# The opening of a fused attention and two-layer feed-forward kernel: order of scores, operand splits, distances and the first weight matrix

## The chip, the cores and the metric

The kernel runs on one core of a Trainium2 chip. The metric is the device time of one execution in microseconds; lower is better. The engines are PE (matrix multiplication), DVE (vector), ACT (scalar), POOL (GpSimd) and SP, which here only issues transfers. Each engine runs its own list of instructions in order; semaphores tie the lists together.

## What is computed

Attention with a few global keys and a short local window and a linear bias by distance, then two feed-forward layers. Cut to what matters here:

```python
# q, k, v: 2 batches, 8 heads, 768 positions, 64 dims; n_global = 8, n_local = 96
scores = q @ k.T / sqrt(64)
rel = pos[:, None] - pos[None, :]
is_global = pos[None, :] < n_global
is_local = (rel >= 0) & (rel < n_local)
dist = where(is_global & ~is_local, n_local, abs(rel))
scores = where(is_global | is_local, scores - slope[h] * dist, -1e9)
x = softmax(scores) @ v                       # 1536 tokens x 512
h = x @ w_in                                  # 512 -> 1024
solu = h * softmax(h)
y = layer_norm(solu) * g_ln @ w_out           # 1024 -> 512
yn = y / rms(y) * rms_g
out = (silu(yn @ w_gate) * (yn @ w_val)) @ w_down   # 512 -> 1536 -> 512
```

Products keep fp32 accuracy by parts: each operand is rounded to a high part and a low rest ("split"), and up to three products of the parts are summed.

## The kernel before

Stage one runs over 12 tiles of 128 tokens: attention, w_in, the gated normalisation and w_out. Stage two runs the second layer over blocks of w_gate, w_val and w_down. Before stage one comes a set-up; the change touches the set-up and the first three tiles.

A tile has four pairs of heads; pair n = 4 x tile + p. Every engine walks positions (t, p), t from -1 to 10: at position (t, p) the attention of tile t + 1 is at pair n = 4(t + 1) + p, while the w_in layer works on tile t. The steps of a pair are: `load_qk` (SP, one slot of `qk_raw` per p, reused when the split of the pair before it is done), `round_qk` (ACT writes `qk_hi`, of which there are two buffers, so that round_qk(n) waits for the scores of pair n - 2), `split_qk` (DVE takes the difference, L1155 and L1156), `score_pair` (PE, four products into `scores`), `take_logits` (DVE adds `bias` and finds the maximum, L1175), `exp_pair` (ACT, L738), `turn_pair` (PE transposes the probabilities, L1576), `copy_turned` (ACT, L748) and `mix_pair` (PE, with `v_in`). Behind pair 3 of a tile come `invert_sums` (DVE), `turn_recip` (PE), `copy_recip` (ACT) and `normalise_x` (DVE, L1193); SP's `finish_x` passes the tile on, ACT's `round_x` and DVE's `split_x` (L1198) split it, and PE's `ffn_in` multiplies it with w_in: two column halves n, each of four blocks k. `exp_hidden` (ACT, L767) follows.

In the set-up POOL writes relative positions and key numbers; DVE makes of them two 128 x 232 distance matrices in eight steps each (`start_distance`, `finish_distance`, L1037 to L1057): number 0 for the first tile of a batch, number 1 for the others. Number 0 is made around the first split, number 1 at position (-1, 0). DVE makes the biases of two heads (`set_bias`), POOL those of the other six (L677) and all eight of number 1 (L690). `find_general` tests whether n_global and n_local fit the fast path; every engine waits for its result (`general_known`) and branches.

w_in and w_out arrive in four transfers of 1 MB through two `staging` buffers, are rounded by ACT in halves (`round_block` at the positions in `round_1`) and split by DVE (`split_block`, L415 and L419), except w_in's second column half, which POOL splits (L695).

PE's list for t = -1 at one position, and the look-ahead of the others:

```python
turn_pair(n, p); score_pair(n + 1, (p + 1) % pairs); mix_pair(a, 1 - even, p)   # PE, t < 0
round_qk(n + 2, (p + 2) % pairs); copy_turned(n, p); exp_pair(n + 1, ...)       # ACT
take_logits(n + 1, ...); split_qk(n + 2, (p + 2) % pairs)                       # DVE
```

For t >= 0 PE already starts a position with score_pair(n + 1).

Of the kernel before, what the change touches and what calls it, by code (L numbers as in the profile page):

```python
# [27 lines left out]
P = 128  # L28
# [14 lines left out]
def fused_kernel(nc, qk_pairs, v_windows, n_global, n_local,  # L43
# [59 lines left out]
    with whole:  # L103
# [29 lines left out]
        with ExitStack() as one:  # L133
# [38 lines left out]
            with ExitStack() as early:  # L172
                rel_i = sbuf(early, "rel_i", [P, 2, WIN], I32)
                key_i = sbuf(early, "key_i", [P, 2, WIN], I32)
# [3 lines left out]
            dist, part = (gated[:, i * 2 * WIN:(i + 1) * 2 * WIN].rearrange("p (v n) -> p v n", v=2)  # L178
                          for i in range(2))
            rel, keep = (y_out[:].rearrange("p i n -> p (i n)")[:, i * 2 * WIN:(i + 1) * 2 * WIN]  # L180
                         .rearrange("p (v n) -> p v n", v=2) for i in range(2))
# [167 lines left out]
        def is_tile(t):  # L349
            return 0 <= t < tiles  # L350
# [25 lines left out]
        def wait_split(engine, c):  # L376

            if c == 1:
                engine.wait_ge(w_in1_split, 2)
            else:  # L380
                engine.wait_ge(w_split, 2 if c == 0 else 2 * c)

        def load_block(sp, c):
            if c >= 2:
                wait_split(sp, c - 2)
            sp.dma_start(staging[:, c % 2], source[plan[c]]).then_inc(staged[c % 2], 16)
# [8 lines left out]
        def round_block(act, c, half):  # L395
            gain = gain_of(*plan[c])
            hi, _, raw, ks = half_block(c, half)
            if half == 0:
                act.wait_ge(staged[c % 2], 16 * (c // 2 + 1))
# [79 lines left out]
        def _(sp):  # L479
# [100 lines left out]
            def one_tile(t, even):  # L580
                a = t + AHEAD
                for p in range(pairs):
                    first = t == 0
                    if first and p == 0:
                        finish_x(t, general)
                    if is_tile(a + 1) and not (t < 0 and p < 2):
                        load_qk(a + 1, p)
                    if p == 1 and is_tile(t) and not first:
                        finish_x(t, general)
                if t < 0:  # L590
                    load_block(sp, 1)
# [4 lines left out]
                if t < 1:  # L596
                    load_block(sp, t + 3)
# [20 lines left out]
        def _(pool):  # L618
# [7 lines left out]
            pool.iota(rel_i[:], pattern=[[0, 2], [-1, WIN]], base=WIN - P, channel_multiplier=1).then_inc(iota_done, 1)  # L626
            pool.memset(key_i[:], FAR).then_inc(iota_done, 1)
            pool.wait_ge(iota_done, 3)
            pool.memset(rel_i[:, 0, 0:WIN - P], -1).then_inc(iota_done, 1)
            pool.memset(rel_i[:, 1, 0:GLOBAL], FAR).then_inc(iota_done, 1)  # L630
            pool.iota(key_i[:, 0, WIN - P:], pattern=[[1, P]], base=0, channel_multiplier=0).then_inc(iota_done, 1)
            pool.iota(key_i[:, 1, 0:GLOBAL], pattern=[[1, GLOBAL]], base=0, channel_multiplier=0).then_inc(iota_done, 1)
# [42 lines left out]
            for h in range(2, heads):  # L675
                slope = 2.0 ** (-8.0 * (h + 1) / heads)
                pool.tensor_scalar(bias[:, 0, h, :], dist[:, 0], -slope / S_SCALE, None, ALU.mult  # L677
                                   ).then_inc(bias_rest, 1)
# [8 lines left out]
            pool.wait_ge(dist_done, 2)  # L687
# [4 lines left out]
            for half in range(2):  # L692
                hi, lo, raw, _ = half_block(1, half)
# [1200 lines left out]
```

## Time and profile before

| | |
|---|---|
| median of 3 runs | 562.22 us (561.65 to 562.44) |
| profiled execution | 561.54 us, of which the span of the profile is 559.4 us |
| first w_in matmul of tiles 0, 1, 2, 3 | 33.30, 57.19, 77.97, 96.57 us |
| PE busy | 523.5 us, 94% of the span |
| DVE, ACT, POOL busy | 440.4, 294.6, 107.7 us |

The median is compared; the rows below belong to the one profiled execution. A row of the timeline gives the start and the length of an instruction (or a run of like ones), its line and tiles, and in brackets how long its engine had been idle and what ended that.

### The profile page before, as it was taken

Reading aid. Unit: us, or ns where it says so; the run is one execution under the profiler, and the core shown is the slowest. Engines: PE = TensorE matmul, PEld = TensorE weight load, DVE = VectorE, ACT = ScalarE, POOL = GpSimd, SP = SyncE. Lnnn points to the kernel's source line nnn. Section 1 sums busy time; section 2 is a strip of 40 time slices with the busy share of each in tenths; the row PEclk is TensorE's granted clock in tenths of the full one; section 3 lists DMA queues with packets and bytes.
Section 4 is the critical chain, followed back from the end, with each engine's and each line's share of the span. In section 5 each row is a group of like instructions: output and inputs, shape, how many; then the busy total and the mean of one; then the engine's idle time right before and its main releaser. Section 6 shows DMA issues by size and latency. Waiting matters only on the chain.

```text
span 559.4 us, 10244 instructions
## 1 busy us (share of the span) xinstructions
PE 523.5 (94%) x3481; PEld 460.7 (82%) x3481; DVE 440.4 (79%) x955; ACT 294.6 (53%) x649; POOL 107.7 (19%) x192
## 2 busy tenths in 40 slices
PE   1775999999999999999999999999999999999997
PEld 1654778888778788877899999999999999999996
DVE  5778989888979987877879857877877787786666
ACT  3667666778787788767756531412432332141221
POOL 4530221041211131324423130030002004000000
PEclk9999899999999999999999999999999999999999
DMA  8666443465444354101030011021021002100013
GB/s 214 184 189 190 113 110 105 132 196 136 139 133 123 89 159 119 39 1 38 1 114 1 12 66 38 1 77 39 1 75 37 0 3 72 37 0 2 26 51 149
DMA packets 23715, 44.93 MB, mean 80 GB/s; under 512 B 2812, under 2 KB 8968, under 8 KB 23672
## 3 DMA queue, kind: packets, MB, share of 16 engines
q1 hardware_dynamic: 23360, 44.38, 26.7%
q8 instruction: 23, 0.38, 0.3%
q14 instruction: 20, 0.16, 0.1%
q10 hardware_dynamic: 312, 0.01, 0.0%
HBM read 39.13 MB, written 5.24 MB: 79 GB/s over the span
## 4 chain that ended last, share of the span: by engine, by line
PE 67%; DVE 18%; ACT 6%; issue 4%; POOL 2%; DMA 1%; ACTq 0%; DVEq 0%; SPq 0%
PE hidden L468 8%; PE hidden L469 8%; PE hidden L470 8%; PE scores_b L470 3%; PE scores_a L470 3%; PE scores_a L469 3%; PE scores_b L469 3%; PE scores_a L468 3%; PE scores_b L468 3%; PE turned L468 3%; PE turned L469 3%; PE turned L470 3%; PE turned L1576 2%; PE y_acc L468 2%; PE y_acc L470 2%
## 5 line engine op out<-in xcount | busy, mean ns | idle before, releaser
L860 ACT ACTIVATE acts<-gate 128x512 fp32r<-128x512 f32 x36 | 22.8, 632 | 117.7 <-DVE gate L1361 110.6
L469 PE MATMUL hidden<-down_lo,acts 128*128 128x512 f32 x144 | 56.6, 393 | 0.0
L470 PE MATMUL hidden<-down_hi,acts 128*128 128x512 f32 x144 | 56.5, 392 | 0.0
L468 PE MATMUL hidden<-down_hi,acts 128*128 128x512 f32 x144 | 56.3, 391 | 0.0
L1378 DVE TENSOR_TENSOR out_acc<-hidden,out_acc 128x512 f32<-128x512 f32 x60 | 41.4, 690 | 12.2 <-PE hidden L470 10.5
L748 ACT ACTIVATE probs_t<-turned 116x512 f32<-116x512 f32 x48 | 28.6, 596 | 40.9 <-PE turned L1576 40.8
L738 ACT ACTIVATE probs<-logits,neg_max 128x232 f32<-128x232 f32 x96 | 45.8, 483 | 5.6 <-DVE neg_max L1175 5.6
L468 PE MATMUL hidden<-in_hi,xt_hi 128*128 128x512 f32 x96 | 42.6, 444 | 5.6 <-DVE xt_lo L1198 3.0
L468 PE MATMUL scores_a<-yt_hi,w_hi 128*128 128x256 f32 x144 | 40.9, 284 | 0.0
L468 PE MATMUL turned<-yt_hi,w_hi 128*128 128x256 f32 x144 | 40.8, 284 | 0.0
L468 PE MATMUL scores_b<-yt_hi,w_hi 128*128 128x256 f32 x144 | 40.8, 283 | 0.0
L469 PE MATMUL scores_b<-yt_lo,w_hi 128*128 128x256 f32 x144 | 40.7, 283 | 0.0
L469 PE MATMUL scores_a<-yt_lo,w_hi 128*128 128x256 f32 x144 | 40.7, 283 | 0.0
L470 PE MATMUL scores_b<-yt_hi,w_lo 128*128 128x256 f32 x144 | 40.7, 283 | 0.0
L470 PE MATMUL scores_a<-yt_hi,w_lo 128*128 128x256 f32 x144 | 40.7, 283 | 0.0
L469 PE MATMUL turned<-yt_lo,w_hi 128*128 128x256 f32 x144 | 40.7, 283 | 0.0
L470 PE MATMUL turned<-yt_hi,w_lo 128*128 128x256 f32 x144 | 40.5, 281 | 0.0
L728 ACT ACTIVATE qk_hi<-qk_raw 128x720 fp32r<-128x720 f32 x48 | 38.3, 799 | 3.5 <-DMA qk_raw<-qk_pairs 2.7
L468 PE MATMUL y_acc<-out_hi,ln_hi 128*128 128x512 f32 x96 | 39.8, 414 | 0.0
L470 PE MATMUL hidden<-in_hi,xt_lo 128*128 128x512 f32 x96 | 38.9, 405 | 0.0
L469 PE MATMUL hidden<-in_lo,xt_hi 128*128 128x512 f32 x96 | 38.9, 405 | 0.0
L1576 PE MATMUL turned<-ident,probs 128*116 128x128 f32 x192 | 31.4, 289 | 7.1 <-ACT probs L738 7.1
(184 smaller groups left out, 1585.6 us busy)
## 6 DMA issues: line engine op xcount, KB each, us to landing
qk_raw<-qk_pairs SPq DMA_DIRECT2D x96, 180.0 KB, 3.2
v_in<-v_windows SPq DMA_DIRECT2D x12, 448.0 KB
w_raw<-w_gate SPq DMA_DIRECT2D x6, 512.0 KB, 3.7
w_raw<-w_val SPq DMA_DIRECT2D x6, 512.0 KB, 4.7
down_raw<-w_down SPq DMA_DIRECT2D x6, 512.0 KB, 3.6
out<-out_acc SPq DMA_DIRECT2D x12, 256.0 KB, 2.0
staging<-w_in SPq DMA_DIRECT2D x2, 1024.0 KB, 7.8
staging<-w_out SPq DMA_DIRECT2D x2, 1024.0 KB, 6.4
```

The source lines that it names most:

```text
L468: pe.matmul(acc, hi, other_hi, start=first, stop=False)
L469: pe.matmul(acc, hi, other_lo, start=False, stop=False)
L470: return pe.matmul(acc, lo, other_hi, start=False, stop=last)
L728: nc.scalar.activation(qk_hi[:, p % 2], qk_raw[:, p], ACT.Copy).then_inc(qk_rounded, 1)
L738: nc.scalar.activation(probs[:, p % 2, h], logits[:, 2 * (p % 2) + h], ACT.Exp, bias=neg_max[:, even, head:head + 1], scale=-1.0, accum_ou ...
L748: nc.scalar.activation(probs_t[:, p], turned[0:HALF, :], ACT.Copy).then_inc(probs_t_ready, 1)
L860: nc.scalar.activation(act_hi[:, half].rearrange("p f n -> p (f n)"), gate[:, half], ACT.Copy).then_inc(act_rounded, 1)
L1378: nc.vector.tensor_tensor(out_acc[:, 4 * b + i], o_ps[i % 2], out_acc[:, 4 * b + i], ALU.add).then_inc(out_added, 1)
L1576: ins = pe.transpose(turned[0:HALF, at:at + P], probs[:, p % 2, h, half * HALF:(half + 1) * HALF], ident[:])
```

## The change

The scores of the next pair go in front of the turn of the present one at t = -1, with the mix of a pair one position later and that of pair 3 behind `turn_recip`. Rounding and splitting of queries and keys runs three pairs ahead instead of two until t = 1 (one extra pair in the set-up, none at (2, 0)). Distances are made by maxima of a relative position (POOL sets the future to a huge value) and of a window test, in three to four steps, with the eight global keys apart; number 0 and its biases are made only for the 128 columns that the first tile uses. `find_general` comes first on DVE, and ACT branches ahead of the first exponential. The w transfers go in halves with a semaphore each, DVE splits all of w_in, PE waits by halves, and SP's order for t = -1 and 0 is written out.

```diff
-        staged = [sem("staged_even"), sem("staged_odd")]
-        w_in1_split = sem("w_in1_split")
+        staged = [[sem(f"staged_{name}_{half}") for half in range(2)] for name in ("even", "odd")]
...
+        def wait_split(engine, c, half=1):
+            engine.wait_ge(w_split, 2 * c + half + 1)
         def load_block(sp, c):
+            for half in range(2):
+                if c >= 2:
+                    wait_split(sp, c - 2, half)
+                load_half(sp, c, half)
+        def load_half(sp, c, half):
+            ks = slice(half * KJ // 2, (half + 1) * KJ // 2)
+            sp.dma_start(staging[:, c % 2, ks], source[plan[c]][:, ks]).then_inc(staged[c % 2][half], 16)
...
-        round_1 = {(-1, 1): [(0, 0)], (-1, 2): [(0, 1)], (0, 0): [(1, 0), (1, 1)],
+        round_1 = {(-1, 1): [(0, 0)], (-1, 3): [(0, 1)], (0, 0): [(1, 0), (1, 1)],
                    (0, 2): [(2, 0)], (0, 3): [(2, 1)], (1, 0): [(3, 0)], (1, 1): [(3, 1)]}
         split_1 = {divmod(pairs * t + p + 1, pairs): halves for (t, p), halves in round_1.items()}
-        del split_1[0, 1]
+        LEAD = 2
+        def next_split(t, p):
+            n = pairs * (t + AHEAD) + p
+            if t < LEAD:
+                return n + 3
+            return None if (t, p) == (LEAD, 0) else n + 2
...
@@ SP: set-up, then t = -1 and t = 0
-            load_block(sp, 0)
+            load_half(sp, 0, 0)
             load_qk(1, 0)
             load_qk(1, 1)
+            load_half(sp, 0, 1)
...
+                if t < 0:
+                    load_qk(1, 2)
+                    load_qk(1, 3)
+                    load_block(sp, 1)
+                    load_qk(2, 0)
+                    return
+                if t == 0:
+                    finish_x(t, general)
+                    load_qk(2, 1)
+                    load_block(sp, 2)
+                    load_qk(2, 2)
+                    load_qk(2, 3)
+                    load_v(1, 1)
+                    load_v(2, even)
+                    load_block(sp, 3)
+                    return
...
@@ POOL
+            pool.iota(rel_i[:], pattern=[[-1, WIN]], base=WIN - P, channel_multiplier=1).then_inc(iota_done, 1)
+            pool.iota(key_i[:], pattern=[[1, GLOBAL]], base=0, channel_multiplier=0).then_inc(iota_done, 1)
             pool.wait_ge(iota_done, 3)
+            pool.tensor_copy(rel[:], rel_i[:]).then_inc(iota_done, 1)
+            pool.wait_ge(iota_done, 4)
+            pool.affine_select(out=rel[:], in_=rel[:], compare_op=ALU.is_ge, fill=float(FAR), base=WIN - P,
+                               pattern=[[-1, WIN]], channel_multiplier=1).then_inc(iota_done, 1)
+            pool.memset(bias[:, 0, :, 0:WIN - P], -MASKED).then_inc(iota_done, 1)
...
-            for half in range(2):
-                hi, lo, raw, _ = half_block(1, half)
-                pool.wait_ge(w_rounded, 2 * 1 + half + 1)
-                pool.tensor_tensor(lo, raw, hi.bitcast(F32), ALU.subtract).then_inc(w_in1_split, 1)
...
@@ ACT
-                    round_qk(n + 2, (p + 2) % pairs)
+                    if next_split(t, p) is not None:
+                        round_qk(next_split(t, p), next_split(t, p) % pairs)
...
-                    if p == 3 and is_tile(a) and t < 0:
-                        copy_recip(a)
...
-                    if p == 3 and is_tile(a) and t >= 0:
+                    if p == 3 and is_tile(a):
                         copy_recip(a)
...
-            exp_pair(0, 0, 0)
             act.wait_ge(general_known, 1)
...
+            round_qk(2, 2)
+            exp_pair(0, 0, 0)
...
@@ DVE
+            def global_distance():
+                dve.wait_ge(iota_done, 6)
+                nc.vector.tensor_scalar(key_dist[:], key_i[:], bounds[:, 0:1], MASKED, ALU.is_ge, ALU.mult
+                                        ).then_inc(setup, 1)
+                dve.wait_ge(setup, 6)
+                nc.vector.tensor_scalar(key_dist[:], key_dist[:], bounds[:, 1:2], None, ALU.max).then_inc(setup, 1)
+            def local_distance(v):
+                at, here = (7, 9)[v], slice((WIN - P, GLOBAL)[v], WIN)
                 dve.wait_ge(setup, at)
+                nc.vector.tensor_scalar(far[:, here], rel[:, here], bounds[:, 1:2], MASKED, ALU.is_ge, ALU.mult
                                         ).then_inc(setup, 1)
+                dve.wait_ge(setup, at + 1)
+                ins = nc.vector.tensor_tensor(dist[:, v, here], rel[:, here], far[:, here], ALU.max)
+                if v == 0:
+                    ins.then_inc(setup, 1)
+                    dve.wait_ge(setup, at + 2)
+                    leading = dist[:, 0, WIN - P:WIN - P + GLOBAL]
+                    nc.vector.tensor_tensor(leading, leading, key_dist[:], ALU.min).then_inc(dist_done, 1)
+                else:
+                    ins.then_inc(dist_done, 1)
+                    nc.vector.tensor_copy(dist[:, 1, 0:GLOBAL], key_dist[:]).then_inc(dist_done, 1)
...
+                    if t == -AHEAD and p == 0:
+                        split_qk(n + 2, 2)
+                    if next_split(t, p) is not None:
+                        split_qk(next_split(t, p), next_split(t, p) % pairs)
...
-                        start_distance(1)
-                        finish_distance(1)
+                        local_distance(1)
...
-            start_distance(0)
+            find_general()
+            global_distance()
             split_qk(0, 0)
-            finish_distance(0)
+            local_distance(0)
             set_bias()
             take_logits(0, 0, 0)
-            find_general()
             split_qk(1, 1)
...
@@ PE
                 for k in ks:
+                    if t == 0 and k % 2 == 0:
+                        wait_split(pe, order["in", n], k // 2)
...
+                        score_pair(n + 1, (p + 1) % pairs)
                         turn_pair(n, p)
-                        score_pair(n + 1, (p + 1) % pairs)
-                        mix_pair(a, 1 - even, p)
+                        if p > 0:
+                            mix_pair(a, 1 - even, p - 1)
                         if p == 3:
                             turn_recip(a)
+                            mix_pair(a, 1 - even, p)
                         continue
```

## Rows read from the trace of the kernel before

**Rows 1.** The page, part 1: busy time of each engine.

```profile
PE 523.5 (94%) x3481; PEld 460.7 (82%) x3481; DVE 440.4 (79%) x955; ACT 294.6 (53%) x649; POOL 107.7 (19%) x192
```

**Rows 2.** Windows: stretch, busy us (instructions) by engine, TensorE clock, DMA share, GB/s.

```profile
8.00:16.00 8.00, 4.02 (x20) 3.32 (x20) 5.54 (x21) 3.25 (x10) 4.78 (x6) 1.00 1.04 287
...
52.00:55.60 3.60, 0.00 (x0) 0.00 (x0) 3.59 (x10) 3.20 (x9) 0.00 (x0) 0.67 0.12 38
...
55.60:60.30 4.70, 4.32 (x13) 3.35 (x14) 4.34 (x15) 1.94 (x4) 3.25 (x5) 0.52 0.29 78
...
240.00:400.00 160.00, 157.24 (x1071) 143.54 (x1070) 123.70 (x213) 77.19 (x151) 37.63 (x48) 1.00 0.11 34
```

**Rows 3.** Timeline to the first turn: start, duration (us), operation, [idle before].

```profile
7.17 0.63 DVE L1155 TENSOR_TENSOR k_lo<-qk_raw,qk_hi 128x464 fp32r<-128x464 f32 x1
...
7.82 0.42 DVE L1156 TENSOR_TENSOR qk_hi<-qk_raw,qk_hi 64x256 fp32r<-64x256 f32 x1
...
9.08 0.41 PE L1564 MATMUL scores_b<-k_lo,qk_hi 128*128 128x232 f32 x1
...
10.74 0.40 DVE L1175 CUSTOM_DVE_ANT_0 logits<-scores_a,bias 128x232 f32<-128x232 f32 x1 [0.15 <-DVE bias L1064]
...
11.76 0.24 DVE L1074 SCALAR_TENSOR_TENSOR general_i<-bounds,general_f 128x1 int32<-128x1 f32 x1
...
13.18 1.11 PE L1576 MATMUL turned<-ident,probs 128*116 128x128 f32 x4 [3.69 <-ACT probs L738]
```

**Rows 4.** Timeline, second distances to the logits of pair 4.

```profile
19.40 0.40 DVE L1057 TENSOR_TENSOR gated<-gated,y_out 128x232 f32<-128x232 f32 x1
...
19.88 7.42 POOL L690 TENSOR_SCALAR bias<-gated 128x232 f32<-128x232 f32 x8 [4.94 <-DVE gated L1057]
...
23.59 1.14 SPq L493 DMA_DIRECT2D v_in<-v_windows  x2
...
27.43 0.40 DVE L1175 CUSTOM_DVE_ANT_0 logits<-scores_a,bias 128x232 f32<-128x232 f32 x1 [0.78 <-PE scores_b L1564]
```

**Rows 5.** Timeline, end of tile 0's attention to its first matmul with w_in.

```profile
31.10 0.68 DVE L1193 TENSOR_TENSOR x<-mixed,x 128x512 f32<-128x512 f32 x1
...
33.30 0.80 PE L468 MATMUL hidden<-in_hi,xt_hi 128*128 128x512 f32 x1 [0.46 <-DVE xt_lo L1198]
```

**Rows 6.** Timeline around the split of the second half of w_in.

```profile
35.66 5.11 POOL L695 TENSOR_TENSOR in_lo<-staging,in_hi 128x1024 fp32r<-128x1024 f32 x2 [8.36 <-ACT in_hi L401]
...
37.38 1.18 DVE L1155 TENSOR_TENSOR k_lo<-qk_raw,qk_hi 128x464 fp32r<-128x464 f32 x1
...
38.58 2.48 DVE L1156 TENSOR_TENSOR qk_hi<-qk_raw,qk_hi 64x256 fp32r<-64x256 f32 x1
...
40.82 0.50 PE L468 MATMUL hidden<-in_hi,xt_hi 128*128 128x512 f32 x1 [2.28 <-POOL in_lo L695]
```

**Rows 7.** Timeline, exponential of tile 0 to the w_in matmuls of tile 2.

```profile
48.15 1.10 ACT L767 ACTIVATE gated<-hidden,h_neg 128x1024 f32<-128x1024 f32 x1
...
51.98 1.40 DVE L419 SCALAR_TENSOR_TENSOR out_lo<-staging,gain_cols,out_hi 128x512 fp32r<-128x512 f32 x2
...
55.66 0.56 PE L1563 MATMUL scores_a<-qk_hi 128*128 128x232 f32 x1 [4.05 <-DVE qk_hi L1156]
...
57.19 0.80 PE L468 MATMUL hidden<-in_hi,xt_hi 128*128 128x512 f32 x1 [0.33 <-DVE xt_lo L1198]
...
77.97 0.50 PE L468 MATMUL hidden<-in_hi,xt_hi 128*128 128x512 f32 x1 [0.59 <-DVE xt_lo L1198]
```

**Rows 8.** Groups by form, 0 to 60 us: busy us, mean ns, idle before.

```profile
L728 ACT ACTIVATE qk_hi<-qk_raw 128x720 fp32r<-128x720 f32 x12 | 9.5, 793 | 3.5 <-DMA qk_raw<-qk_pairs 2.7 <-issue 0.8
...
L738 ACT ACTIVATE probs<-logits,neg_max 128x232 f32<-128x232 f32 x20 | 9.5, 478 | 5.6 <-DVE neg_max L1175 5.6
...
L748 ACT ACTIVATE probs_t<-turned 116x512 f32<-116x512 f32 x9 | 5.3, 588 | 6.3 <-PE turned L1576 6.3
...
L415 DVE TENSOR_TENSOR in_lo<-staging,in_hi 128x1024 fp32r<-128x1024 f32 x2 | 2.5, 1226 | 0.1
```

More of the change, by code:

```diff
@@ L172, in fused_kernel @@
             with ExitStack() as early:
-                rel_i = sbuf(early, "rel_i", [P, 2, WIN], I32)
-                key_i = sbuf(early, "key_i", [P, 2, WIN], I32)
+                rel_i = sbuf(early, "rel_i", [P, WIN], I32)
+                key_i = sbuf(early, "key_i", [P, GLOBAL], I32)
+                rel = sbuf(early, "rel", [P, WIN])
+                far = sbuf(early, "far", [P, WIN])
+                key_dist = sbuf(early, "key_dist", [P, GLOBAL])
             ln_hi = sbuf(one, "ln_hi", [P, K1, P], F32R)
             ln_lo = sbuf(one, "ln_lo", [P, K1, P], F32R)
[L178 to L181, printed above, removed]
+            dist = gated[:, 0:2 * WIN].rearrange("p (v n) -> p v n", v=2)
             h_max = sbuf(one, "h_max", [P, 2])
@@ L581, in one_tile @@
                 a = t + AHEAD
+                if t < 0:
[14 more added lines that the diff above has]
+                    return
                 for p in range(pairs):
-                    first = t == 0
-                    if first and p == 0:
+                    if is_tile(a + 1):
+                        load_qk(a + 1, p)
+                    if p == 1:
                         finish_x(t, general)
[L586 to L591, printed above, removed]
                 if is_tile(a + 1):
@@ L685, in _ @@
                           ).then_inc(gen_iota, 1)
-            pool.wait_ge(dist_done, 2)
+            pool.wait_ge(dist_done, 3)
             for h in range(heads):
@@ L1028, in _, with find_general @@
                                            in1=bounds_f[:, :, 0], op0=ALU.mult, op1=ALU.add).then_inc(setup, 1)
-            DIST_STEPS = 7
-            DISTANCE = (3, 12)
-            def start_distance(v):
-                at = DISTANCE[v]
-                dve.wait_ge(iota_done, 7)
+            def find_general():
+                dve.wait_ge(setup, 3)
+                nc.vector.tensor_scalar(general_f[:], bounds[:, 0:1], float(GLOBAL), None, ALU.is_gt).then_inc(setup, 1)
+                dve.wait_ge(setup, 4)
+                nc.vector.scalar_tensor_tensor(out=general_f[:], in0=bounds[:, 1:2], scalar=float(PREV + 1),
+                                               in1=general_f[:], op0=ALU.is_gt, op1=ALU.max).then_inc(setup, 1)
+                dve.wait_ge(setup, 5)
+                nc.vector.scalar_tensor_tensor(out=general_i[:], in0=bounds[:, 1:2], scalar=1.0,
+                                               in1=general_f[:], op0=ALU.is_lt, op1=ALU.max).then_inc(general_known, 1)
@@ L1035, in start_distance @@
                 dve.wait_ge(setup, at)
-                nc.vector.tensor_scalar(part[:, v], key_i[:, v], bounds[:, 0:1], None, ALU.is_lt).then_inc(setup, 1)
-                nc.vector.tensor_scalar(keep[:, v], rel_i[:, v], 0.0, None, ALU.is_ge).then_inc(setup, 1)
-                dve.wait_ge(setup, at + 2)
-                nc.vector.tensor_scalar(dist[:, v], part[:, v], -MASKED, MASKED, ALU.mult, ALU.add
+                nc.vector.tensor_scalar(far[:, here], rel[:, here], bounds[:, 1:2], MASKED, ALU.is_ge, ALU.mult
@@ L1620, in ffn_in @@
                     pe.wait_ge(ln_steps, LN_STEPS * (t - 1) + 2)
-                if 0 in ks and t == 0:
-                    wait_split(pe, order["in", n])
                 for k in ks:
+                    if t == 0 and k % 2 == 0:
+                        wait_split(pe, order["in", n], k // 2)
                     ins = product(pe, hidden[:, n], xt_hi[:, even, k], xt_lo[:, even, k],
@@ L1648, in ffn_out @@
                         pe.wait_ge(ln_split, N1 * t + n + 1)
-                        if t == 0:
-                            wait_split(pe, order["out", n])
+                    if t == 0 and k % 2 == 0:
+                        wait_split(pe, order["out", n], k % KJ // 2)
                     if k == 0 and (t >= 1):
```

48 lines of the change are left out of this document (4 added, 44 removed).

## The prediction, made before the changed kernel was run

> **What bounds the kernel now.** The page comes first: PE is busy for 94% of the span [rows 1]. The windows show where: from 240 to 400 us PE works 157.24 of 160 us at the full granted clock [rows 2]. Between 77.97, where tile 2's w_in work begins, and 96.57, where tile 3's does, PE waits hardly 1 us. So what is won before 78 us passes through to the end, and no more than the opening can be won. The timeline of the opening shows a chain of waits in four places. Pair 4's logits, at 27.43, start when POOL has finished eight biases of number 1, which ran for 7.42 us from 19.88, as soon as DVE had made the second distances (19.40 + 0.40) [rows 4]. The first w_in product of tile 0 comes at 33.30 [rows 5]. Its second column half waits 2.28 us for POOL's split, until 40.82 [rows 6]. From the exponential at 48.15 on DVE has a queue (split of w_out 51.98, then tile 1's x, logits, splits) that PE waits for: 4.05 us before 55.66 and again before 57.19 [rows 7].
>
> **The change part by part.** Prices: round 0.79, one exponential 0.48 (a pair 1.0 with its read-out), copy of a turn 0.59 [rows 8]; a split 1.07 (7.17 to 8.24), a pair of scores 1.25 (8.24 to 9.49), logits of a pair 0.7, four turns 1.1 [rows 3]. I lay the new order on these, each step starting when its engine and its operands are free.
>
> *Set-up.* `find_general`, now first on DVE, is three one-column steps of about 0.2 (the last 0.24 [rows 3]); two eight-column steps follow. Together about 1.0, in place of the four wide steps that stood in front of the first split, which therefore starts at about 7.0. POOL's preparation (iota, copy, select, memset) is not in the trace in this form; six steps at no more than 7.42 / 8 = 0.93 each [rows 4] take 5.6 at the most and need only the identity matrix in front, so DVE, which reads them first at about 6.5, hides nearly all of it; what ends later costs its lateness in full. Behind the split, number 0 takes three steps and two biases on 128 columns. A 232-column step with two inputs takes 0.40 [rows 4], a one-column step 0.24; I take 0.2 to 0.3 for each and 1.2 for five, bounds 1.0 and 2.0. So logits of pair 0 start at 9.4 instead of 10.74 [rows 3]. The branch cost PE 1.2 us behind `general_known` (11.76 + 0.24 to 13.18 [rows 3]); now the test is known before 7 us, and each branch (0 to 1.2 us) is taken while its engine waits for the first logits or the second split. DVE's own comes behind split 1; it is hidden by the scores of pair 1 (1.25), and costs up to 1.2 if it isn't.
>
> *Pairs 0 to 3.* Logits 0 end at 10.1, split 1 at 11.25, scores 1 at 12.5, in front of turn 0. ACT meanwhile rounds pair 2 (9.35 to 10.15), which delays the first exponential by 0.4, hidden, since turn 0 now waits behind scores 1. Logits 1 end at 13.3; splits 2 and 3 stand in front of the distances and end at 15.4 (3 is rounded 12.55 to 13.35). Number 1 is now two wide steps of at most 0.40 [rows 4] and an eight-column copy, 0.9 in place of eight wide steps, so it ends at 16.3 instead of 19.80. POOL's 7.42 us then end at 23.8, and pair 4's logits start at 23.85 instead of 27.43: **3.6 us early**; bounds 2.6 (wide prices and a branch in sight) and 4.0. Everything else that they need is there: scores 2 at 14.4, 3 at 17.2, 4 at 20.0 to 21.2, behind the mixes.
>
> Beside POOL's in_lo, two DVE steps took 1.18 and 2.48 us instead of 0.63 and 0.42 [rows 3, 6], so POOL and DVE can slow one another. POOL's eight biases run in the new order beside the splits of pairs 4 and 5 and of a quarter of w_in. The 7.42 us of before already hold two pairs' splits and most of such a quarter, and I keep them. The Trainium skill (GPSIMD Engine Reference, Key points) says that GpSimd shares its SBUF interfaces with VectorE and contends with steps that have two SBUF inputs; by that rule the splits, which are closer together now, would stretch the biases further, and if that were one more split, 1.07, the sum would be 3.5 instead of 4.6.
>
> *End of tile 0's attention.* `turn_recip` follows the inverted sums as before, but mix 3 now stands behind it, and scores 5 behind mix 3, so that `take_logits` of pair 5, which DVE runs ahead of `split_x`, waits. In my order: inverted sums 25.4, recip turned 26.5, mix 3 27.4, x 27.45 to 28.1, scores 5 28.6, logits 5 29.4, split_x 30.1. The first w_in product starts at 30.1 instead of 33.30 [rows 5]: the stretch from logits 4 grew from 5.87 to 6.3, **0.4 lost**; bounds 0 and 1.0.
>
> *Second half of w_in.* DVE now splits it: two more steps of 1.23 [rows 8], while the 2.6 us by which POOL's work stretched DVE's steps at 37.38 and 38.58 [rows 6] go. PE needs only the first quarter before it starts. Split 7 ends at 31.2, the second quarter of w_in's first half at 32.4, logits 6 at 34.2, split 8 at 35.3 and the third quarter at 36.5: the product of 40.82 starts at 36.55. The stretch shrinks from 7.52 to 6.4, **1.1 won**; bounds 0.4 (PE slow for longer: a 512-column product took 0.80 at 33.30 and 0.50 at 40.82 [rows 5, 6]) and 1.3.
>
> *To tile 1.* From there ACT's chain turn 6, copy, exponential, first w_out part, round 10, `exp_hidden` has the same steps as before and ends at 44.0 instead of 48.15, 0.1 lost. DVE's queue to `split_x` of tile 1 is also the same, with split 11 in the place of split 10; so the w_in work of tile 1 starts at 53.0 instead of 57.19. The wait of 4.05 us for split 10 [rows 7] goes, but logits 9, further back in the same queue, are late next, and it gains nothing by itself: 0, bounds -0.3 and +0.3.
>
> *Tile 1.* Position (2, 0) has no split; DVE reaches tile 2's `split_x` 1.07 earlier. PE waited 0.59 there [rows 7]; I take **0.4**, bounds 0 and 0.8.
>
> The transfers: the queue is full early (287 GB/s from 8 to 16 us [rows 2]). With 0.52 MB of w_in instead of 1.05 in front of pair 4's keys, each need has 0.7 us or more to spare by that rate. The extra issues on SP (four halves at about 0.57, as 1.14 for two [rows 4]) lie in waits of that queue.
>
> Sum: 3.6 - 0.4 + 1.1 - 0.1 + 0 + 0.4 = 4.6. The profiled execution took 561.54, so the changed one would take 556.9; the median of the runs is 0.68 above that execution, and on it the forecast is 562.2 - 4.6 = 557.6.
>
> **The rivals.**
>
> *The clock is kept.* The granted clock averages 0.67 over 52.0 to 55.6, while PE is idle, and 0.52 over 55.6 to 60.3: 2.4 GHz fell to 1.2, and tile 1's first w_in products ran at half speed [rows 2]. PE's 4.32 busy us there would be about 2.2 at 2.4 GHz. In my order the idle time there is 3.0 us, then scores, then 1.8 us. If the clock stays, up to 2.1 us more are won; DVE is nearly as full (4.34 of 4.7), and I count 1.2 of it: 556.4. Against it: PE idles for longer in sum, and the clock fell inside the old gap, so I give this 0.15. The Trainium skill (TensorE: Matmul & The Clock Gate, HAM oscillation) says that the gate closes again when the array has idled; the trace agrees, and by that rule the forecast's 557.6 stands.
>
> *The opening yields half.* The number 1 distances or DVE's splits in front of them come late (round 3 waits for scores 1, which wait for split 1; any branch or wide step on that chain counts in full), and the clock rises later. Then term one is 2.6, term two -1.0, term three 0.5: with -0.1 about 2 us, 560.2. 0.18.
>
> *Nothing comes through.* The quarters of w_in on DVE (2.45) are on the path and the old stretch of 2.6 us was no contention: with half of term one lost too, 1.8 - 0.4 + 1.1 - 2.6 = -0.1: 562.3. 0.06.
>
> *Slower: the values of tile 1 come late.* `load_v(1, 1)` was issued at 23.59 [rows 4], 20 us ahead of its need. Now it stands behind `finish_x(0)` (28.3), three loads of keys and both halves of the next w block, whose second waits for the split that ends at 32.4. It is issued at about 35.3, with 1.72 MB to move after 32.4, 6.2 us at 287 GB/s [rows 2]: landing between 38.6 and 41.5. Tile 1's mix wants it at 43.8, so only 2.3 us are spare. Every us beyond that is one us of PE: a landing after 48.4 (43.8 and the 4.6 won) makes the kernel slower, one at 50 gives 563.8. The rate speaks against it: 0.07.
>
> **How the numbers follow.** Forecast as worked out (3 to 5.5 us won) 0.54, clock kept 0.15, half 0.18, nothing 0.06, slower 0.07. A change within 0.2%, 1.1 us, is about what a measurement of this kernel can't tell from none. Faster: 0.54 + 0.15 + 0.18 = 0.87; same 0.06; slower 0.07. The range leaves out the last two and the tips: from 555.9 (the clock kept and the good bounds of terms one and three) to 560.3 (the half case). The likeliest case alone spans 556.7 to 559.2.
>
> **What would show it.** Right: the logits of pair 4 near 23.9, released by POOL's biases that start near 16.3; the first w_in product near 30.1, the second half's near 36.6 without a POOL row in front; tile 1's near 53, tile 2's 4.6 us before 77.97, and 18.6 us per tile from there. POOL has no in_lo rows, and no DVE split is over 1.3 us. Wrong: pair 4's logits released by something else than POOL; a wait of the mix for `v_in`; a wait of PE for w_split at the third quarter that is longer than 2 us; a granted clock that stays at 1.00 through 45 to 55, or is low in another tile.

## The result, and the profile after

The changed kernel takes 558.09 us (median of 4 runs, 557.13 to 558.40) against 561.93 us (4 runs) for the kernel before: ratio 0.9924, 95% interval 0.9909 to 0.9940; the medians differ by 3.8 us. In a later set of runs on one chip it was 557.40 us (6 runs, 556.60 to 558.08) against 562.37, ratio 0.9905, 0.9888 to 0.9923. The profiled execution of the first set took 558.40 us with a span of 556.3, against 559.4 in [rows 1], 3.1 less.

The page, part 1, of the changed kernel:

```profile
PE 523.1 (94%) x3481; PEld 460.9 (83%) x3481; DVE 437.4 (79%) x949; ACT 294.8 (53%) x649; POOL 101.2 (18%) x189
```

POOL lost its 5.1 us of w_in, and its six biases of number 0, now on 128 columns, take 1.5 us less. DVE took over that split and has shorter distances; PE and ACT did the same work. The timeline of the changed kernel, with the rows that answer to [rows 3 to 7]:

```profile
6.37 0.16 DVE L1048 SCALAR_TENSOR_TENSOR general_i<-bounds,general_f 128x1 int32<-128x1 f32 x1
...
9.41 0.40 DVE L1182 CUSTOM_DVE_ANT_0 logits<-scores_a,bias 128x232 f32<-128x232 f32 x1 [0.16 <-DVE bias L1081]
...
12.18 1.05 PE L1585 MATMUL turned<-ident,probs 128*116 128x128 f32 x4
...
16.20 7.41 POOL L706 TENSOR_SCALAR bias<-gated 128x232 f32<-128x232 f32 x8 [3.90 <-DVE gated L1074]
...
19.64 0.28 PE L1573 MATMUL scores_a<-k_lo,qk_hi 128*128 128x232 f32 x1
...
23.74 0.40 DVE L1182 CUSTOM_DVE_ANT_0 logits<-scores_a,bias 128x232 f32<-128x232 f32 x1 [1.65 <-issue]
...
25.31 1.11 PE L1621 MATMUL turned_x<-ident,recip_wide 128*128 128x128 f32 x4 [2.98 <-DVE recip_wide L1194]
...
30.03 0.80 PE L473 MATMUL hidden<-in_hi,xt_hi 128*128 128x512 f32 x1 [0.57 <-DVE xt_lo L1205]
...
34.89 0.63 PE L473 MATMUL hidden<-in_hi,xt_hi 128*128 128x512 f32 x1
...
35.10 1.72 SPq L498 DMA_DIRECT2D v_in<-v_windows  x4
...
37.12 0.50 PE L473 MATMUL hidden<-in_hi,xt_hi 128*128 128x512 f32 x1 [0.66 <-DVE in_lo L414]
...
44.45 1.10 ACT L779 ACTIVATE gated<-hidden,h_neg 128x1024 f32<-128x1024 f32 x1
...
50.73 0.35 PE L1572 MATMUL scores_a<-qk_hi 128*128 128x232 f32 x1 [2.83 <-DVE neg_max L1182]
...
53.48 0.80 PE L473 MATMUL hidden<-in_hi,xt_hi 128*128 128x512 f32 x1 [2.03 <-DVE xt_lo L1205]
...
74.82 0.50 PE L473 MATMUL hidden<-in_hi,xt_hi 128*128 128x512 f32 x1
```

The test is known at 6.5 instead of 12.0, logits 0 start at 9.41 instead of 10.74, and the turn at 12.18 stands behind scores 1. POOL's eight biases start at 16.20 instead of 19.88, last as long as before (7.41 against 7.42), and release pair 4's logits at 23.74 (DVE had been idle for 1.65 us; that it waited for POOL is shown by an experiment below). The product of w_in's second half at 37.12 now waits 0.66 us for DVE's split, not for POOL. At 50.73 PE has been idle for 2.83 us, for logits 9 and no longer for split 10, as before 55.66 in [rows 7], and `split_x` ends the wait before 53.48.

The windows of the changed kernel (columns as in [rows 2]; the clock stands before the last two):

```profile
24.00:32.00 8.00, 6.12 (x25) 4.67 (x26) 6.16 (x18) 6.24 (x15) 0.00 (x0) 0.58 0.50 129
32.00:36.00 4.00, 4.00 (x15) 3.28 (x14) 2.18 (x8) 1.80 (x3) 0.00 (x0) 0.57 0.92 263
51.00:54.00 3.00, 0.97 (x5) 0.76 (x5) 2.85 (x9) 2.83 (x7) 1.07 (x1) 0.75 0.60 172
54.00:57.00 3.00, 3.00 (x11) 2.33 (x9) 2.37 (x8) 0.00 (x0) 2.46 (x6) 0.50 0.80 230
57.00:60.00 3.00, 3.00 (x13) 2.48 (x12) 2.14 (x3) 2.70 (x7) 0.00 (x0) 0.61 0.44 126
240.00:400.00 160.00, 157.87 (x1078) 144.78 (x1079) 124.86 (x214) 76.25 (x147) 37.59 (x48) 1.00 0.10 34
```

From 240 to 400 us nothing has changed. The granted clock is low from 25.2 to 35.5 us and again from 52.5 to 59.4, in front of and in tile 1. The same column reads 1.00 over 24 to 36 us in the kernel before, but its products say otherwise:

```profile
35.60 0.63 PE L470 MATMUL hidden<-in_hi,xt_lo 128*128 128x512 f32 x1
...
36.54 0.40 PE L468 MATMUL hidden<-in_hi,xt_hi 128*128 128x512 f32 x1
```

A product on 512 columns took 0.63 us there until 35.60 and 0.40 from 36.54 on. In the changed kernel it takes 0.63 at 34.89, where the granted clock is low. So in the kernel before, PE ran at the pace of 1.2 GHz until about 36 us, and the column's 1.00 ahead of that is not borne out; the same holds for the first windows of every run here, and for 8 to 16 us in [rows 2]. What is new is that PE reached the higher pace early (scores take 0.28 us each at 19.64, and 0.41 in [rows 3]) and lost it again at 25.2, after standing idle since 22.33. Against the kernel before, the low clock from 25 to 35.5 us is therefore no loss; it is a gain that did not last.

| first w_in product of | before | after | gained |
|---|---|---|---|
| (logits of pair 4) | 27.43 | 23.74 | 3.69 |
| tile 0 | 33.30 | 30.03 | 3.27 |
| tile 0, second half | 40.82 | 37.12 | 3.70 |
| tile 1 | 57.19 | 53.48 | 3.71 |
| tile 2 | 77.97 | 74.82 | 3.15 |

Tile 3 follows 18.6 us later in both (96.57 and 93.42).

### The profile page after: what moved, and what is told of

It reads as the page before. It is cut to its first block, busy times and chain, and to the rows that moved or that the text cites. A ratio compares the mean times of both kernels' runs of the same rounds, so it can differ in the third digit from the quotient of the medians.

```text
span 556.3 us, 10240 instructions
## 1 busy us (share of the span) xinstructions
PE 523.1 (94%) x3481; PEld 460.9 (83%) x3481; DVE 437.4 (79%) x949; ACT 294.8 (53%) x649; POOL 101.2 (18%) x189
## 3 DMA queue, kind: packets, MB, share of 16 engines
q1 hardware_dynamic: 23424, 44.38, 27.6%
## 4 chain that ended last, share of the span: by engine, by line
PE 72%; DVE 16%; ACT 6%; issue 4%; POOL 1%; DMA 1%; ACTq 0%; DVEq 0%; SPq 0%
PE hidden L473 9%; PE hidden L474 8%; PE hidden L475 8%; PE scores_b L475 3%; PE scores_a L475 3%; PE scores_b L474 3%; PE scores_a L474 3%; PE scores_a L473 3%; PE scores_b L473 3%; PE turned L473 3%; PE turned L474 3%; PE turned L475 3%; PE mixed L1600 2%; PE y_acc L473 2%; PE y_acc L475 2%
## 5 line engine op out<-in xcount | busy, mean ns | idle before, releaser
L760 ACT ACTIVATE probs_t<-turned 116x512 f32<-116x512 f32 x48 | 28.6, 596 | 38.3 <-PE turned L1585 38.2
L475 PE MATMUL y_acc<-out_hi,ln_lo 128*128 128x512 f32 x96 | 37.7, 393 | 0.0
```

What stands on the lines that cost most here:

```text
L475: return pe.matmul(acc, lo, other_hi, start=False, stop=last)
L760: nc.scalar.activation(probs_t[:, p], turned[0:HALF, :], ACT.Copy).then_inc(probs_t_ready, 1)
```

## The experiments

All are edits of the changed kernel. Each has a ratio to the kernel before, measured beside it; the changed kernel's two ratios are 0.9924 and 0.9905.

**The changed kernel once more.**

> The changed kernel once more, as the yardstick for the runs beside it. Both theories: about 558.1 us, ratio to before 0.993. Theory A (the part of the forecast that did not come, about 0.8 us at the median and 1.5 us in the profiled execution, went to the TensorE clock): the low clock lies in two stretches, from the gap before the recip of tile 0 (25 to 35 us) and from the gap before tile 1's scores (52.5 to 59), and where these stretches shift between executions, the time shifts by up to 1 us with them. Theory B (DVE's new splits of w_in are late): no shift of the clock needed; the wait of PE before the second half of w_in (0.66 us at 37.12) is there each time.

557.40 us, ratio 0.9905. Its profiled execution had a span of 554.5, 1.8 less than the other, with the same instructions. Timeline and windows of this second execution:

```profile
28.61 0.40 DVE L1182 CUSTOM_DVE_ANT_0 logits<-scores_a,bias 128x232 f32<-128x232 f32 x1 [0.36 <-PE scores_b L1573]
...
36.07 0.50 PE L473 MATMUL hidden<-in_hi,xt_hi 128*128 128x512 f32 x1 [1.73 <-DVE in_lo L414]
...
52.45 0.80 PE L473 MATMUL hidden<-in_hi,xt_hi 128*128 128x512 f32 x1 [1.57 <-DVE xt_lo L1205]
...
73.14 0.50 PE L473 MATMUL hidden<-in_hi,xt_hi 128*128 128x512 f32 x1
```

```profile
24.00:32.00 8.00, 5.89 (x30) 4.62 (x30) 6.22 (x18) 6.28 (x15) 0.00 (x0) 0.79 0.47 119
32.00:36.00 4.00, 2.19 (x11) 1.54 (x10) 3.13 (x9) 3.18 (x8) 0.00 (x0) 1.00 0.91 257
51.00:54.00 3.00, 1.55 (x4) 1.27 (x5) 2.90 (x11) 1.80 (x3) 1.89 (x3) 0.50 0.86 241
54.00:57.00 3.00, 3.00 (x12) 2.46 (x11) 2.37 (x8) 0.73 (x2) 1.64 (x4) 0.64 0.57 162
57.00:60.00 3.00, 3.00 (x20) 2.56 (x19) 2.29 (x7) 3.00 (x8) 0.00 (x0) 1.00 0.33 102
```

Both executions are alike to 28.6 us (logits of pair 5 at 28.61 and 28.65). Then the first stays at the low clock until 35.5, this one only until 28.9: over 32 to 36 the granted clock is 1.00 against 0.57. The second half's product starts at 36.07 instead of 37.12, although PE waits 1.73 us for DVE here instead of 0.66; tile 1 starts 1.03 earlier, tile 2 1.68 earlier. The shift of theory A is shown: it is there without an edit, and it has the size of what was missed. Over the ten recorded executions the three with a mean granted clock of 0.991 took 556.60 to 557.45 us, the other seven (0.982 to 0.988) 557.13 to 558.40. That the clock is the whole of what was missed is not shown: the runs below that keep it move the time by less than its spread.

**w_in's second half split by POOL again.**

```diff
-            engine.wait_ge(w_split, 2 * c + half + 1)
+            if c == 1:
+                engine.wait_ge(w_in1_split, half + 1)
+            else:
+                engine.wait_ge(w_split, 2 * max(c - 1, 0) + half + 1)
...
+        del split_1[0, 1]
...
+            for half in range(2):
+                hi, lo, raw, _ = half_block(1, half)
+                pool.wait_ge(w_rounded, 2 * 1 + half + 1)
+                pool.tensor_tensor(lo, raw, hi.bitcast(F32), ALU.subtract).then_inc(w_in1_split, 1)
```

(The `del` takes that half from DVE's list.)

> The changed kernel with the split of w_in's second column half back on POOL (by halves, PE waits by halves as now). The forecast's step: DVE steps beside POOL stretch by about 2.6 us against 2.4 us of work saved, so that the products of the second half start about as now (36.5 to 37.5 us) and the time is the same or up to 1 us more (558.1 to 559.1). Theory B: DVE is relieved of 2.36 us and PE's wait of 0.66 us goes, so tile 1 starts 0.6 us earlier, 557.5. If POOL is the slow one after all (two steps of 2.4 to 2.75 us behind the rounding at 32.0): the second quarter comes at 37.2 and nothing waits for it.

556.64 us (5 runs, 555.00 to 557.07), ratio 0.9882, 0.9862 to 0.9902: no slower, perhaps 0.8 us faster than the changed kernel (the intervals overlap). Timeline of this run:

```profile
32.14 4.75 POOL L716 TENSOR_TENSOR in_lo<-staging,in_hi 128x1024 fp32r<-128x1024 f32 x2 [8.52 <-ACT in_hi L404]
...
34.74 2.64 DVE L1171 TENSOR_TENSOR k_lo<-qk_raw,qk_hi 128x464 fp32r<-128x464 f32 x1 [0.17 <-ACT qk_hi L749]
...
35.73 0.48 PE L478 MATMUL hidden<-in_hi,xt_hi 128*128 128x512 f32 x1
```

POOL's two steps do stretch a DVE step (2.64 instead of 0.64, 2.0 us against 2.36 of work saved), but PE no longer waits: the second half's product starts at 35.73, 0.34 earlier than in the better of the two executions of the changed kernel, though the clock was low until 34.4. That DVE splits this half is not what the change won by. What the two kernels share is the wait by halves: POOL's second step ends at 36.89 here, 1.16 us behind the product, while the kernel before waited for both steps (35.66 + 5.11 = 40.77, product at 40.82 [rows 6]). No run put the wait for both back. Theory B's wait is real and small.

**Turn in front of the scores again.**

```diff
+                        turn_pair(n, p)
                         score_pair(n + 1, (p + 1) % pairs)
-                        turn_pair(n, p)
```

> The changed kernel with the turn of a pair in front of the next pair's scores again at t = -1, all else kept. Forecast's theory: scores 1 wait for the first exponential and start at 12.1 instead of 11.2, the distances number 1 end about 1 us later (17.2), POOL's biases and with them pair 4's logits start at 24.8 or, if the chain of four pairs is then the longer one, at 25.3 instead of 23.7: 1.0 to 1.6 us slower than the changed kernel, 559.1 to 559.7. Rival (only the shorter distances and the early test matter; the order is hidden behind POOL's biases): the same as the changed kernel, 558.1.

559.80 us (6 runs), ratio 0.9943, 0.9925 to 0.9962: 2.4 us slower than the changed kernel in the same set. Timeline:

```profile
11.13 1.11 PE L1585 MATMUL turned<-ident,probs 128*116 128x128 f32 x4 [1.90 <-ACT probs L750]
...
16.89 7.03 POOL L706 TENSOR_SCALAR bias<-gated 128x232 f32<-128x232 f32 x8 [4.55 <-DVE gated L1074]
...
25.39 0.41 PE L1572 MATMUL scores_b<-qk_hi 128*128 128x232 f32 x1
...
26.06 0.40 DVE L1182 CUSTOM_DVE_ANT_0 logits<-scores_a,bias 128x232 f32<-128x232 f32 x1 [1.01 <-PE scores_b L1573]
```

POOL's biases end at 23.92, but pair 4's logits wait for their scores (1.01 us) until 26.06: the chain of four pairs, each with the turn in it, is the longer one. It had been expected at 25.3 and came 0.8 us later. Part of that is PE's pace, which the expectation left out: scores still take 0.41 us each at 25.39, 0.28 at 19.64 in the changed kernel. So the 2.4 us are the worth of the order together with the earlier rise of the clock that it brought; no run parts the two.

**Two pairs ahead throughout.**

```diff
-        LEAD = 2
+        LEAD = -2
...
-            round_qk(2, 2)
             exp_pair(0, 0, 0)
...
-                    if t == -AHEAD and p == 0:
-                        split_qk(n + 2, 2)
```

(with this value of LEAD every position rounds and splits pair n + 2.)

> The changed kernel with rounding and splitting of queries and keys two pairs ahead throughout, as before the change. My theory: the look-ahead by three wins nothing at tile 1, where logits 9 are late instead of split 10, and costs 1.07 us at the start, since split 3 stands in front of the distances number 1: without it they end near 15.1, pair 4's logits start near 22.7 instead of 23.7, and the kernel is 0.5 to 1.1 us faster than the changed one (557.0 to 557.6), unless PE's chain of pairs 1 to 4 is then the longer one (logits 4 at 23.7 again, same time). Rival (the wait of 4.05 us before 55.66 was for split 10, and taking it away is what won the time): tile 1 starts 1 us or more later against pair 4 than now, and the kernel is 0.5 to 1.5 us slower, 558.6 to 559.6.

555.44 us (4 runs, 554.90 to 555.79), ratio 0.9866, 0.9844 to 0.9887: 2.0 us faster than the changed kernel by the medians. Timeline:

```profile
15.12 7.46 POOL L706 TENSOR_SCALAR bias<-gated 128x232 f32<-128x232 f32 x8 [2.80 <-DVE gated L1073]
...
22.70 0.40 DVE L1181 CUSTOM_DVE_ANT_0 logits<-scores_a,bias 128x232 f32<-128x232 f32 x1 [0.78 <-issue]
...
49.99 0.37 PE L1569 MATMUL scores_a<-qk_hi 128*128 128x232 f32 x1 [2.73 <-DVE qk_hi L1162]
...
51.52 0.50 PE L473 MATMUL hidden<-in_hi,xt_hi 128*128 128x512 f32 x1 [0.82 <-DVE xt_lo L1204]
```

Without split 3 in front of them the distances let POOL start at 15.12 and pair 4's logits at 22.70, as expected to 0.1 us. PE waits for split 10 again (2.73 us), and tile 1 starts 16.37 us behind the second half's product of tile 0 (35.15), as in the changed kernel (53.48 - 37.12 = 16.36). So looking three pairs ahead moves that wait and wins nothing there, and it costs 1.04 at the start. The rival is out. Of the 2.0 us the rows show 1.0 at pair 4's logits and, against the second execution of the changed kernel, 0.9 at the second half and at tile 1 (36.07 and 52.45); against the first it is 2.0 there (37.12 and 53.48). The rest is within what the clock shifts.

**Own waits for the pairs of tile 1.**

```diff
-                if n == pairs:
-                    dve.wait_ge(bias_others, heads)
+                if pairs <= n < 2 * pairs:
+                    dve.wait_ge(bias_others, 2 * (p + 1))
```

> The changed kernel, but each pair of tile 1 waits only for its own two biases of POOL, not all eight before its first logits. If POOL's biases are what releases pair 4's logits (the forecast's first term), these start when DVE has finished the first quarter of w_in, at about 22.1 us instead of 23.74, the first w_in product near 28.4 instead of 30.0, and PE's gap in front of the recip shrinks from 3.0 us to about 1.4, so that the clock has less reason to fall there: 1.6 us faster than the changed kernel from the wait, up to 2.5 with the clock, 555 to 556. Rival (something else ends last there, the label of the profile being an inference): the logits stay at 23.7 and the time at 557.4 to 558.1.

554.22 us (4 runs, 554.03 to 555.61), ratio 0.9854, 0.9839 to 0.9869: 3.2 to 3.9 us faster than the changed kernel by the medians, 2.9 to 3.9 by the ratios. Timeline:

```profile
22.02 0.39 DVE L1182 CUSTOM_DVE_ANT_0 logits<-scores_a,bias 128x232 f32<-128x232 f32 x1
...
23.57 0.66 PE L1621 MATMUL turned_x<-ident,recip_wide 128*128 128x128 f32 x4 [1.24 <-DVE recip_wide L1194]
...
27.10 0.51 PE L473 MATMUL hidden<-in_hi,xt_hi 128*128 128x512 f32 x1 [1.21 <-DVE xt_lo L1205]
```

Pair 4's logits start behind DVE's own queue, without idle time, 1.7 us earlier; tile 0's first product comes 2.9 us earlier, more than the wait: PE's gap in front of the recip is 1.24 us instead of 2.98, the turn of the recip takes 0.66 us instead of 1.11, and the clock falls only at 34.6. This shows that POOL's eight biases were what released the logits, as the first term of the forecast had it.

**PE's gap before the recip filled.**

```diff
+                            fill(16)
                             turn_recip(a)
```

> The changed kernel with 16 needless transposes of the identity matrix on PE in its gap in front of the recip of tile 0 (22.3 to 25.3 us); they write to a bank that nothing reads before tile 0's w_out. If the idle gap is what lets the clock fall and the low clock from 25 to 29 or 35 us is what the forecast missed: the granted clock stays at 1.00 there, the product of w_in's second half starts at about 36.0 instead of 37.1, and the kernel is 0.5 to 1.0 us faster, about 557. If the clock falls nevertheless, the same time; if the transposes run at the low clock they end late and cost up to 1 us.

556.50 us (5 runs), ratio 0.9901, 0.9886 to 0.9916. Windows and timeline:

```profile
24.00:32.00 8.00, 5.42 (x36) 4.10 (x35) 7.08 (x22) 7.07 (x16) 0.00 (x0) 1.00 0.57 155
32.00:36.00 4.00, 2.10 (x12) 1.53 (x11) 3.17 (x4) 2.29 (x7) 0.00 (x0) 1.00 0.91 250
```

```profile
28.82 0.51 PE L473 MATMUL hidden<-in_hi,xt_hi 128*128 128x512 f32 x1 [1.21 <-DVE xt_lo L1205]
...
35.17 0.50 PE L473 MATMUL hidden<-in_hi,xt_hi 128*128 128x512 f32 x1 [1.90 <-DVE in_lo L414]
```

The clock stays at 1.00 from 24 to 36, and the products start 1.2 and 1.95 earlier than in the first execution of the changed kernel (0.9 to 1.2 against the second), with pair 4's logits where they were (23.73). So with the gap filled the clock does not fall here, and without it the fall delays recip, mix and scores. The time is not clear of the changed kernel's: 0.9 us less in medians than the second set and 1.6 than the first, but by the ratios only 0.2 and 1.3 (0.9901 against 0.9905 and 0.9924).

**PE's gaps before tile 1 filled** (`fill(20)` behind the turn at (1, 0), `fill(14)` behind the scores at (1, 1)).

> The changed kernel with 20 and 14 needless transposes in the two gaps of PE in front of tile 1's w_in (47.9 to 50.7 and 51.4 to 53.5 us). If the clock's fall there costs what the rows of the kernel before suggest, about 2 us of PE of which about 1.2 are in sight: the granted clock stays at 1.00 from 45 to 70, tile 1 lasts about 20 us instead of 20.7 to 21.3, and the kernel is about 1.2 us faster. Rival (DVE's queue is the bound of tile 1, the clock costs nothing): the same time with the clock kept.

556.82 us (4 runs), ratio 0.9896, 0.9881 to 0.9911. Windows:

```profile
51.00:54.00 3.00, 2.51 (x21) 2.18 (x20) 2.85 (x10) 2.77 (x7) 1.15 (x1) 1.00 0.64 170
54.00:57.00 3.00, 3.00 (x18) 2.51 (x17) 2.37 (x9) 1.46 (x6) 2.38 (x6) 1.00 0.82 234
```

The clock is kept and tile 1 lasts 19.80 us (53.40 to 73.20) instead of 21.34 or 20.69, as expected to 0.2 us. So PE is the bound there and not DVE alone. The time again moved by no more than the spread: its ratio of 0.9896 lies within the interval of the second set.

**The test behind the first logits again** (`find_general` after `take_logits(0, 0, 0)`).

> The changed kernel with the test for the fast path behind the first logits again, as before the change. The distances come 0.5 us earlier, but the result is known near 10.2 us instead of 6.5, so that ACT, which branches ahead of round 2, ends round 2 and the first exponential about 1 us later, and PE starts scores 1 up to 0.8 us later (branch of 1.2 us behind 10.2 against split 1 at 11.2). If these lie on the chain to pair 4's logits, the kernel is 0.3 to 1.0 us slower than the changed one; if the branches were hidden anyway, the same.

557.90 us (6 runs), ratio 0.9928, 0.9912 to 0.9944. Timeline:

```profile
10.47 0.27 DVE L1048 SCALAR_TENSOR_TENSOR general_i<-bounds,general_f 128x1 int32<-128x1 f32 x1
...
12.08 0.53 PE L1573 MATMUL scores_a<-qk_hi 128*128 128x232 f32 x1 [2.86 <-DVE qk_hi L1164]
...
17.07 7.49 POOL L706 TENSOR_SCALAR bias<-gated 128x232 f32<-128x232 f32 x8 [4.79 <-DVE gated L1075]
...
24.70 0.40 DVE L1183 CUSTOM_DVE_ANT_0 logits<-scores_a,bias 128x232 f32<-128x232 f32 x1 [1.65 <-issue]
```

The result is known 4.1 us later, POOL's biases start 0.87 later and pair 4's logits 0.96 later: the test was on the chain. Scores 1 start 0.90 later (12.08 instead of 11.18). Of this, 0.6 is the test's three steps, which now stand in front of split 1 (10.66 instead of 10.05), and only 0.3 is left for PE's branch, which the forecast had priced at up to 1.2. Put first, the steps cost nothing: without them in front, DVE waits 0.26 us for the first rounding and logits 0 come no earlier (9.45). ACT's branch stays ahead of its first exponential in this run, which it was not before the change. In the medians it is 0.5 us slower than the changed kernel of one set and 0.2 faster than that of the other, so not clear of it; the first w_in product came at 29.93, no later, with the clock at 1.00 until 27.6 instead of 25.2.

**Combinations.** POOL split, two ahead and own waits together:

> The changed kernel with three edits: w_in's second half split by POOL, queries and keys two pairs ahead, and each pair of tile 1 waiting for its own biases. By the sum of the single runs (0.8, 2.0 and about 1.6 us faster, less what they share, since the early logits are won twice): 553.5 to 555. If they take away the same wait, no more than the best of them: 555.4.

554.97 us (5 runs), ratio 0.9871, 0.9854 to 0.9888: no better than the own waits alone, which fits edits that all take away the same wait. With PE's gap at (1, 0) filled by 32 transposes as well:

> The changed kernel with three edits (w_in's second half split by POOL, two pairs ahead, own waits for the pairs of tile 1) and 32 needless transposes on PE behind the turn at (1, 0), in its gap in front of tile 1's second scores. If the low clock from 48 to 55 is what made tile 1 last 21.2 us there, the clock stays and the kernel is about 1 us faster than without the transposes (554.97): 554. If not, 555.

554.13 us (4 runs, 553.59 to 554.80), ratio 0.9858, 0.9841 to 0.9875. Own waits with the two filled gaps:

> The changed kernel, each pair of tile 1 waiting only for its own biases, and 20 and 14 needless transposes in the two gaps in front of tile 1's w_in. By the sum of the single runs (own waits 554.22, filled gaps 0.6 to 1.2 us faster): 553 to 553.6. If the clock's fall only moves to another gap: 554.2.

554.26 us (4 runs, 553.13 to 554.98), ratio 0.9857, 0.9837 to 0.9876; its windows:

```profile
25.00:50.00 25.00, 18.62 (x139) 15.32 (x139) 21.72 (x56) 20.54 (x45) 0.74 (x1) 1.00 0.83 218
50.00:75.00 25.00, 24.18 (x154) 19.77 (x154) 21.38 (x60) 16.25 (x42) 5.85 (x12) 1.00 0.34 97
```

The clock is whole and the profiled span the shortest with the one before (551.6 and 551.5), but the median is that of the own waits alone, so a kept clock did not bring the 553 to 553.6 that were expected of it. And with two ahead:

> As the run with own waits and filled gaps, but two pairs ahead throughout, and the 32 transposes in one gap. If looking ahead by three is a loss at the start whatever releases pair 4's logits, this is the fastest, 552.5 to 553.5; if with the own waits the third split is hidden, the same as with three ahead, 553 to 554.2.

554.71 us (5 runs, 553.44 to 555.75), ratio 0.9857, 0.9839 to 0.9876. The own waits and these last three can't be told apart. The rows do show one thing that looking three pairs ahead wins: with the clock kept, tile 1 lasts 19.80 us in both runs that fill its gaps and look three ahead (53.40 to 73.20, 49.81 to 69.61), and 20.29 and 20.28 in both that look two ahead (49.74 to 70.03, 51.96 to 72.24). These runs also differ in where the transposes stand. The simplest that beats both kernels is the one with the own waits: two lines, 8.0 us under the kernel before.

## Why the prediction was right, point by point

*Term one* (3.6 early at pair 4's logits): measured 3.69, with POOL at 16.20 where 16.3 was forecast. What released them is shown by the own waits, the order of scores and turn by its undoing (2.4 us), the early test by the later start of POOL (0.87). That the shorter distances carry their share was only argued: no run put the old ones back.

*Term two* (0.4 lost): 5.87 became 6.29, 0.42 lost. Mix 3 and scores 5 stood where they were laid. All its prices (four turns 1.1, a pair of scores 1.25) were taken from rows at PE's lower pace, and PE ran at that pace here. That the clock would rise before this stage and fall in it, and that with the clock kept the first product would come at 28.82 instead of 30.03, was not foreseen.

*Term three* (1.1 won, bounds 0.4 and 1.3): 7.52 became 7.09 in the first execution, 0.43 won, and 6.08 in the second, 1.44. The bound of 0.4 had been named for PE slow for longer, and that is what it was: PE reached the higher pace about 3 us behind the first product in the kernel before, 5.4 us behind it in the first execution, and ahead of it in the second. Scores 6, logits 6 behind them and DVE's third quarter move with it (logits 6 start at 33.83 in the first execution and 32.12 in the second, the third quarter at 35.84 and 34.79). But for that bound, the working took the moment for fixed. The reason that the forecast gave, DVE's work against POOL's stretching, was priced near enough (2.0 of stretch where 2.6 was taken, 2.36 of work where 2.45 was), but it is not the source of the win: with POOL's split kept, the product comes no later.

*To tile 1* (0.1 lost and 0): 7.33 and 7.33, 9.04 and 9.03. DVE's queue and the logits are late next, as said.

*Tile 1* (0.4 won): failed in sign. The stretch went from 20.78 to 21.34 in the first execution and 20.69 in the second. The term counted the split that (2, 0) no longer has, and with the clock kept that is what it brings (20.3 with two pairs ahead, 19.80 with three). But PE at the low clock was the bound. The low stretch lasted 6.8 us in both kernels (53.2 to 60.1 before by [rows 2], 52.5 to 59.4 after); since tile 1 now starts early in it, 5.9 us of it lie in tile 1 instead of 2.9, and 3.7 in the second execution.

*The transfers* (0.7 or more to spare): ACT waited 0.94 and 0.81 us for keys, until 15.74 and 21.84. Neither delayed a split, since DVE reached it later.

*The sum* was 4.6; the stages gave 3.15 in the execution whose rows are shown and 4.83 in the second (77.97 to 73.14), medians 3.8 and 5.0. Up to tile 1 the mechanism was right stage by stage, but for the source of term three; that the total came so near is in part luck, since the clock moved it by 1.7 us from one execution to the other. (By its own terms the forecast's range is 555.8 to 560.2, and 1.72 MB at 287 GB/s take 6.0 us; neither changes a conclusion.) The rival of the kept clock did not come in the changed kernel: the clock fell in front of tile 1 as before. It also fell at one place more, at 25.2 us, since the quicker pairs had raised it there and then left PE idle for 2.98 us. A granted clock that is low in another tile had been named as a sign of being wrong; it stands in the column, but PE was at the same pace there in the kernel before. The Trainium skill (TensorE: Matmul & The Clock Gate, Part 1) says that activity releases the gate and that the point varies between runs; the two executions agree, with PE back at the higher clock at 35.5 us in the one and at 28.9 in the other. These 6.6 us are far more than the spread of 0.5 us that the Trainium skill gives there.

*Values of tile 1*: issued at 35.10 (35.3 forecast); the mix at 44.59 did not wait for them. *Half the opening* and *nothing* did not occur.

## What to carry to other kernels

Lay the new order out step by step on measured durations, and look for the one wait that releases the next stage; here a wait for all eight of another engine's products, where two would do, cost 3 to 4 us, not much less than the whole change had won, and splitting it took two lines. A look-ahead that fills an engine's queue in front of a critical step costs its length there, even where it takes the longest wait of the profile away elsewhere. In a start-up that leaves PE idle for 3 us, give the clock its own line in the range, and read PE's pace from the length of equal instructions as well as from the clock's column.

## What the runs showed of the hardware

Two executions of one program differed by 1.8 us of span, alike up to 28.6 us and then apart in the stretches of low granted clock (25.2 to 35.5 against 25.4 to 28.9; 52.5 to 59.4 against 49.3 to 56.2). The profile's clock column read 1.00 from the start of every run, while products of 512 columns took 0.63 us until about 36 us in the kernel before and 0.40 from then on. Sixteen transposes of a constant in a gap of 3 us were enough to hold the granted clock at 1.00 from 24 to 36 us; in total time no run shows this clear of the spread.

POOL's subtraction on 128 x 1024 stretched one DVE step from 0.64 to 2.64 us: the step ended 0.5 us behind the second of POOL's two subtractions (37.38 and 36.89), and the next step took its usual 0.42. In the kernel before, the step of 2.48 us ended 0.3 us behind POOL as well (41.06 and 40.77).
